# Full 128-row operands for the products over the last 64 of 320 features

## The edit

The 64-row products get 128 rows. In experts and gated layer the low part of x, rows 64 to 127 included (it has its 64 features twice, like the high part), meets all 128 rows of the weights, so that low x low is added for these features. In the logits, rows 0 to 63 of the third block of weights are cleared once, so that they add nothing.

```diff
@@ gate_tables, VectorE
                 nc.vector.memset(keep.v1[b][:], 0.0).then_inc(v1_cleared, 1)
+            nc.vector.memset(keep.wr[0:P - REM, KF, :], 0.0)
             dve.wait_ge(v1_cleared, B)
@@ attention, logits
                 for k in range(KF + 1):
-                    r0 = 0 if k < KF else P - REM
-                    last = nc.tensor.matmul(p_lg, xt[r0:P, k, :], keep.wr[r0:P, k, :], start=(k == 0), stop=(k == KF))
+                    last = nc.tensor.matmul(p_lg, xt[:, k, :], keep.wr[:, k, :], start=(k == 0), stop=(k == KF))
@@ experts, layer1
-                    nc.tensor.matmul(p_h[n][:], xl[0:REM, KF, :], wt[0:REM, bass.ds(at + (L1REM + n * HW), HW)],
+                    nc.tensor.matmul(p_h[n][:], xl[:, KF, :], wt[:, bass.ds(at + (L1REM + n * HW), HW)],
                                      start=False, stop=True).then_inc(l1_done, 1)
@@ gated, hidden
-                pairs += [(gh[:, KF, cols], xh[:, bass.ds(par, 1), KF, :]), (gh[0:REM, KF, cols], xl[0:REM, bass.ds(par, 1), KF, :])]
+                pairs += [(gh[:, KF, cols], xh[:, bass.ds(par, 1), KF, :]), (gh[:, KF, cols], xl[:, bass.ds(par, 1), KF, :])]
```

## The computation

```python
# x: (3072, 320), the attention's output
logits = x @ w_gate                        # w_gate: (320, 8); w_output_gate likewise
e_idx = np.argmax(logits, axis=1)
h = np.maximum(x[mask] @ w1[e], 0.0)       # w1[e]: (320, 1024), for each expert e
ye = h @ w2[e]                             # w2[e]: (1024, 320)
# gated layer on the experts' result
gate = 1.0 / (1.0 + np.exp(-(x @ w_gate)))  # (320, 1536)
val = x @ w_val                             # (320, 1536)
out = gate * val @ w_out                    # (1536, 320)
```

## The kernel as it stood

| | |
|---|---|
| median of the runs | 1005.66 us |
| the profiled execution's own span | 1008.2 us |
| TensorE matmul busy | 935.1 us (93%), 4941 instructions |
| TensorE weight load busy | 737.4 us (73%), 4942 instructions |
| VectorE / ScalarE / GpSimd busy | 401.7 / 282.0 / 278.9 us |
| span 60 to 190 us | matmul busy 126.96 of 130.00, granted clock 0.99 |
| span 250 to 560 us | matmul busy 293.86 of 310.00, granted clock 0.97 |
| span 620 to 1008 us | matmul busy 383.38 of 388.00, granted clock 1.00 |
| largest share of the chain that ended last | p_v and p_g at line 1455: 16% and 15% |

### Profiler output for the unedited kernel

One profiled execution on the slowest core, in us unless ns is written; L12 is line 12 of the kernel. 1 busy time (PEld: TensorE's weight loads), 2 busy tenths in 40 slices (PEclk: granted clock), 3 DMA queues, 4 the chain that ended last, 5 costly groups with the idle time before them and its releaser, 6 DMA issues. The chain is left out here.

```text
span 1008.2 us, 16419 instructions
## 1 busy us (share of the span) xinstructions
PE 935.1 (93%) x4941; PEld 737.4 (73%) x4942; DVE 401.7 (40%) x769; ACT 282.0 (28%) x592; POOL 278.9 (28%) x279
## 2 busy tenths in 40 slices
PE   0999999846999999999995999999999999999998
PEld 0898888734788788777773777777777777777775
DVE  8388888961232222322335542222222222222221
ACT  3334444321222322222223332222222222222211
POOL 7134344652765666530005002002002002000000
PEclk9999999967999999999996999999999999999999
DMA  6445489238677888573102001001001001000000
GB/s 233 118 123 161 147 248 245 68 123 253 201 241 225 265 259 256 161 233 110 47 32 71 1 1 32 27 1 31 26 0 31 26 0 31 26 0 1 27 1 26
DMA packets 55170, 103.48 MB, mean 103 GB/s; under 512 B 5920, under 2 KB 41120, under 8 KB 54368
## 3 DMA queue, kind: packets, MB, share of 16 engines
q0 software_dynamic: 20080, 57.55, 18.9%
q1 hardware_dynamic: 30960, 38.01, 11.9%
q10 hardware_dynamic: 4096, 7.51, 2.5%
HBM read 86.53 MB, written 16.32 MB: 102 GB/s over the span
## 5 line engine op out<-in xcount | busy, mean ns | idle before, releaser
L1455 PE MATMUL p_v<-wt 128*128 (+1 forms) x576 | 164.4, 416 | 0.0
L1455 PE MATMUL p_g<-wt 128*128 (+1 forms) x576 | 160.1, 409 | 2.3 <-issue 2.3
L1417 DVE TENSOR_TENSOR gh<-p_v,sg 128x512 f32<-128x512 f32 x72 | 49.8, 691 | 265.5 <-PE p_v L1455 253.2
L1455 PEld LDWEIGHTS p_v<-wt 128*128 128x128 f32 x576 | 102.1, 187 | 57.3 <-issue 43.1
L1455 PEld LDWEIGHTS p_g<-wt 128*128 128x128 f32 x576 | 105.6, 189 | 44.6 <-issue 28.9
L130 POOL TENSOR_TENSOR wt<-raw,wt 128x2048 f32 (+5 forms) x26 | 101.3, 3904 | 66.8 <-DMA wt<-in_w 46.9
L1177 PE MATMUL ep_h<-wt,exh 128*128 x310 | 99.9, 420 | 2.0 <-DVE exl L1104 2.0
L1467 PE MATMUL p_o<-wt,ghh 128*128 128x320 f32 x288 | 96.1, 334 | 0.4 <-DVE ghl L1419 0.4
L1311 POOL DMA_INDIRECT yg<-ys_sorted,keep_pos x24 | 23.4, 973 | 259.8 <-PE gp_x L1444 252.9
L1363 ACT CAST ghh<-gh 128x512 fp32r<-128x512 f32 x72 | 44.6, 620 | 173.2 <-DVE gh L1417 173.2
L1360 ACT ACTIVATE sg<-p_g 128x512 f32<-128x512 f32 x72 | 43.1, 598 | 168.0 <-PE p_g L1455 168.0
(11 more groups left out here) (224 smaller groups left out, 1477.6 us busy)
## 6 DMA issues: line engine op xcount, KB each, us to landing
wt<-in_w POOLq DMA_DIRECT2D x8, 1280.0 KB
raw<-in_w POOLq DMA_DIRECT2D x7, 1280.0 KB, 15.9
wt<-in_w POOLq DMA_DIRECT2D x8, 1024.0 KB
raw<-in_w POOLq DMA_DIRECT2D x7, 1024.0 KB, 12.3
kv<-in_kv ACTq DMA_DIRECT2D x20, 320.0 KB, 3.1
xin<-xs_sorted SPq DMA_DIRECT2D x32, 192.0 KB, 4.8
ys_sorted<-ey SPq DMA_DIRECT2D x31, 192.0 KB, 1.9
ktk<-in_k SPq DMA_DIRECT2D x24, 180.0 KB
```

The lines of the kernel that those rows point to most:

```text
L1417: nc.vector.tensor_tensor(h[f % 2][:], p_v[:], sg[f % 2][:], ALU.mult).then_inc(h_done, 1)
L1455: last = nc.tensor.matmul(bank[:], w, x.rearrange("p u t -> p (u t)"), start=(i == 0), stop=(i == len(pairs) - 1))
```

## Measured

Faster: a run takes 7.1% less time than it did.

The changed kernel takes 934.29 us (median of 4 runs, 929.84 to 937.15) where the kernel before, on the same chip, takes 1005.34 us. The ratio is 0.9286, with a 95% interval of 0.9252 to 0.9320: 71 us or 7.1% less. The forecast was 899 us, 888 to 922 us; the direction held, the size was too large by half (107 us against 71 us).

What follows compares the result with a forecast made beforehand. The prediction took TensorE, through the distance between product starts, to bound the kernel. Savings of 75 us (gated) and 32 us (experts) sum to 107 us: 1005.7 - 107 = 899 us, range 888 to 922 us.

Steps and rivals of the forecast that it cites:

- The engine drains twice per group: Gated and expert groups: TensorE idles 0.36 us before the 64-row load, another 0.24 or 0.25 us before the next; change removes both.
- The places of the gaps: Idle time ahead of and behind the 64-row load in gated and expert groups; experts 0.37 us ahead, 0.25 us behind.
- the unchanged number of products: Whole kernel: the change adds nothing to the number of products.
- nothing was to be had: Logits: their 64-row load has 0.7 us of idle time in 50, so no saving.
- Eight loads at 0.213 us would be 1.70 us, so about 0.52 us is saved: Gated groups take 2.26 or 2.22 us; eight full loads would take 1.70 us, saving about 0.52 us per group.
- 75 us: Gate and value products: total saving forecast for their 144 groups at about 0.52 us each.
- 32 us: Experts: total saving forecast for 62 groups, from gaps of 0.37 us ahead and 0.25 us behind.
- VectorE, ScalarE and the weight transfers have room: Work beside TensorE: these can keep up with tiles a tenth to a sixth shorter.
- the gaps belong to the last product of a group, whatever its rows: Rival for the group ends: full rows keep the gaps, leaving 1005 us; chance of within 0.3% was 0.02.
- the slower clock: Rival in both stages: granted clock falls from 1.00 to 0.80, adding 163 us, 1062 us; chance of slower was 0.03.

## Afterwards

### Why the prediction had the direction right and the size wrong

**Main cause of the measured time.** The kernel became 71 us faster (1005.3 to 934.3 us) because TensorE no longer goes from 128-row to 64-row operands and back in each group of eight products. At each such change the weight load waits instead of running beside the product ahead of it. A 64-row product inside a stream of 128-row, 512-column products cost the gated layer 0.39 us beyond what a full one costs (a block of 28 products took 6.21 us with two of them and 5.42 us without, 0.79 us less), and there are 144 in the gated layer and 62 in the experts. With the gated groups alone changed to 128 rows the kernel took 951.9 us, with the expert groups alone 990.6 us, in place of 1004.6 us. That it is the switch was shown twice: 96 rows in place of 64 gave 938.9 us, nearly all of the gain, and the 64-row products left as they were but put back to back, which halves the number of switches, gave 975.3 us, 29 us less than before. Half of the cost of the switches would have been 39 us; of the 10 us that are missing, 4 were lost in the first two blocks of the gated layer at a granted clock of 0.50.

The Trainium skill, "TensorEngine Tiling (Array Packing)", section "Key Properties", states that changing the tiling mode drains TensorE, and its "Available Configurations" lists modes of 128, 64 and 32 rows. These traces agree: 0.36 us of idle time ahead of the 64-row load, 0.24 to 0.36 us ahead of the 128-row load behind it, none between two 64-row loads.

**"The engine drains twice per group": right.** The idle time ahead of the expert groups' last load fell from 23.0 to 2.9 us. The places of the gaps and the unchanged number of products (4941) were right too. Of the logits the forecast said that nothing was to be had, as their 64-row load had 0.7 us of idle time in 50 loads; they were not changed by themselves, and the gated and the expert groups changed one at a time gave 67 of the 71 us. Their products have only 16 columns, so little is under way when the row count changes; that reading was not tested either.

**"Eight loads at 0.213 us would be 1.70 us, so about 0.52 us is saved": wrong, and this is most of the miss.** The forecast took the distance of two full products for 0.213 us, and so the saving of a group for 0.52 us. Eight full products take 1.83 us, so a group of 2.13 us saves 0.3 us, and the products behind it start another 0.1 us sooner: 0.39 us together. The distance had been taken from weight loads, (1.49 - 0.19) / 6 = 0.217 us and (1.43 - 0.19) / 6 = 0.207 us, and set against the length of a whole group. But loads run ahead of their products by a varying lead. Behind the short 320-column products the load leads its product by 0.14 us (699.62 and 699.76 us), behind a drain by 0.01 us (701.88 and 701.89 us), and in an undisturbed run the lead settles at 0.22 to 0.23 us (703.31 and 703.53 us, 705.12 and 705.35 us in the kernel after). A run of loads whose lead moves shows a distance that the products don't keep. The trace of the kernel before had the right number, in the products of the same block ahead of the drain:

```profile
699.76 1.54 PE L1455 MATMUL p_g<-wt 128*128 x6
```

Six products end 1.54 us after the first starts; the last lasts 0.39 us, so the distance is (1.54 - 0.39) / 5 = 0.230 us, and eight take 1.84 us. With it the sum comes to 144 x 0.39 = 56 us in the gated layer (measured 54.8 us over 71 of the 72 blocks) in place of 75 us, and to 62 x 0.34 = 21 us in the experts in place of 32 us: 77 us together, or 928 us.

For a warm engine the Trainium skill, "TensorE: Matmul & The Clock Gate", section "Back-to-back issue gap", gives N / 2.4 + 2.5 ns for an isolated gap, about 216 ns for 512 columns, and about 131 ns for a sustained stream of loads and products. Here fp32r products with a weight load each stand 230 ns apart at a granted clock of 1.00, longer than both; the measurement decides.

**"VectorE, ScalarE and the weight transfers have room": wrong for the experts.** GpSimd was left out of that list. It prepares one expert's weights every 27.3 us, of which about 7 us are its own wait for them to arrive, while three tiles, all that some experts have, went from 3 x 9.28 = 27.8 us to 3 x 8.52 = 25.6 us. TensorE then waited 5.0 us in four tiles for work that it had not waited for before, and 1 us more for an input tile behind the large weight transfers. The experts gained 15.8 us in place of 21. When GpSimd's work per expert was cut by about 5 us, that wait vanished, but the kernel took 932.3 us against 934.3 us, within the spread, and an input wait had grown from 2.5 to 5.7 us.

**The range.** Its upper end, 922 us, would have needed 83 us. It allowed for waits, but not for an error in the distance itself, by which every group is multiplied: 0.13 us too much in 144 groups and 0.18 us too much in 62 are 30 us of the 36 us that were missing. The other 6 us are the new waits. The rival that the gaps belong to the last product of a group, whatever its rows, fell; so did the slower clock: the granted clock stayed 1.00 in every stretch of 50 us from 550 to 900 us. Where attention ends it was lower than before, 0.63 and 0.50 in the two stretches of 10 us from 190 to 210 us in place of 1.00 and 0.83, but the experts' first product still started 2.2 us earlier than before.

### What to carry to other kernels

In a stream of long 128-row products a single 64-row product costs as much as 2.7 full ones here (0.23 + 0.39 us against 0.23 us): pad its operands to full rows if the data can be there anyway, or put the 64-row products next to each other so that the engine switches less often (a pair then cost 0.43 us in place of 0.79 us). Price a product by the start-to-start distance of undisturbed products of the same shape, never by that of weight loads, whose lead over the products moves. When a stage gets a tenth shorter, compare every producer's period per unit of work with the new length, also of engines whose share of busy time is low.

### What the runs showed of the hardware

- In a stream of 512-column products, a change of the operands' rows from 128 to 64 leaves the weight load idle for 0.36 us ahead of the 64-row load, and the change back for 0.24 us; 96 rows behave nearly like 128 (0.04 us), and 64 behind 64 has no idle time.
- The cost does not end with the product: behind the switch back the second 128-row product also starts late, 0.33 us in place of 0.23 us after the first, whose load had no lead.
- 512-column fp32r products with a weight load each stand 0.230 us apart at a granted clock of 1.00, 320-column ones 0.147 us (twelve in 1.77 us).
